# Moving the on-chip start addresses of x, h and the split weights within a 512-byte unit

**Profiler page.** One profiled execution on the slowest core, in us unless ns is written; L12 is line 12 of the kernel. 1 busy time (PEld: TensorE's weight loads), 2 busy tenths in 40 slices (PEclk: granted clock), 3 DMA queues, 4 the chain that ended last, 5 costly groups with the idle time before them and its releaser, 6 DMA issues.

```text
span 1357.4 us, 25706 instructions
## 1 busy us (share of the span) xinstructions
PE 1345.2 (99%) x9552; PEld 1128.8 (83%) x9552; DVE 742.9 (55%) x1103; ACT 606.8 (45%) x1137; POOL 394.2 (29%) x303
## 2 busy tenths in 40 slices
PE   8999999999999999999999999999999999999998
PEld 7999878888888888888888888888888888888886
DVE  7888845533333333333333333344777777776766
ACT  8899942211111111121121121122677777777765
POOL 9899741101001001011011011011354344344332
PEclk9999999999999999999999999999999999999999
DMA  8778521101101101101101101011000000000011
GB/s 283 260 263 283 183 79 39 39 17 45 40 16 39 39 15 39 39 15 39 39 15 41 44 30 46 16 39 39 0 23 23 0 24 23 0 23 0 24 47 71
DMA packets 36426, 79.41 MB, mean 59 GB/s; under 512 B 4000, under 2 KB 4128, under 8 KB 36384
## 3 DMA queue, kind: packets, MB, share of 16 engines
q1 hardware_dynamic: 36240, 78.88, 17.5%
q10 hardware_dynamic: 144, 0.00, 0.0%
HBM read 69.38 MB, written 4.77 MB: 55 GB/s over the span
## 4 chain that ended last, share of the span: by engine, by line
PE 96%; POOL 1%; DVE 1%; issue 1%; ACT 0%; DVEq 0%; POOLq 0%
PE ps L1106 43%; PE ps L1119 43%; PE ps L1007 3%; PE ps L1046 3%; PE ps L1083 2%; PE ps L1075 2%; POOL r_sc L408 1%; PE ps L1035 1%; PE ps L1096 0%; DVE h_ang L919 0%; POOL x_lo L413 0%; DVE acc L976 0%; PE ps L987 0%; DVE h_ang L924 0%; DVE k_mix L772 0%
## 5 line engine op out<-in xcount | busy, mean ns | idle before, releaser
L1119 PE MATMUL ps<-h_hi,w_split 128*128 128x512 f32 x1728 | 578.7, 389 | 1.5 <-DVE h_lo L929 1.5
L1106 PE MATMUL ps<-x_hi,w_split 128*128 (+1 forms) x1728 | 578.4, 389 | 1.0 <-issue 1.0
L603 ACT ACTIVATE h_hi<-ps 128x512 fp32r<-128x512 f32 x192 | 114.9, 598 | 621.8 <-PE ps L1106 621.8
L845 DVE SCALAR_TENSOR_TENSOR h_lo<-ps,h_hi 128x512 fp32r<-128x512 f32 x192 | 132.7, 691 | 463.2 <-ACT h_hi L603 463.2
L1119 PEld LDWEIGHTS ps<-h_hi,w_split 128*128 128x128 f32 x1728 | 324.3, 188 | 69.8 <-DVE h_lo L929 2.3
L1106 PEld LDWEIGHTS ps<-x_hi,w_split 128*128 128x128 f32 x1728 | 324.4, 188 | 68.8 <-issue 1.4
L1106 PE MATMUL ps<-x_lo,w_split 128*128 (+1 forms) x864 | 336.1, 389 | 0.0
L1119 PE MATMUL ps<-h_lo,w_split 128*128 128x512 f32 x864 | 336.1, 389 | 0.0
L434 POOL TENSOR_TENSOR w_split<-w_raw,w_split 128x512 f32 (+1 forms) x72 | 105.1, 1462 | 683.0 <-ACT w_split L575 683.0
L471 POOL TENSOR_TENSOR h_lo<-h_ang,h_hi 128x512 fp32r<-128x512 f32 x94 | 122.3, 1301 | 247.7 <-ACT h_hi L656 247.7
L1119 PEld LDWEIGHTS ps<-h_lo,w_split 128*128 128x128 f32 x864 | 162.2, 188 | 33.6
(11 more groups left out here) (81 smaller groups left out, 979.0 us busy)
## 6 DMA issues: line engine op xcount, KB each, us to landing
rk<-rk_groups SPq DMA_DIRECT2D x23, 1280.0 KB, 6.2
p_bc<-p_rows SPq DMA_DIRECT2D x48, 256.0 KB, 3.1
w_raw<-w_up SPq DMA_DIRECT2D x12, 768.0 KB, 4.9
w_raw<-w_dn SPq DMA_DIRECT2D x12, 768.0 KB, 5.4
vv<-v_groups SPq DMA_DIRECT2D x24, 256.0 KB, 3.3
out<-acc SPq DMA_DIRECT2D x5, 768.0 KB, 3.8
x_lo<-y_sb SPq DMA_DIRECT2D x36, 96.0 KB, 2.7
rk<-rk_groups SPq DMA_DIRECT2D x1, 768.0 KB, 4.7
```

Of the source, the lines that this page charges most:

```text
L603: nc.scalar.activation(h_hi[k % HB][:, :], ps[:, k % 2, :], ACT.Relu).then_inc(relu_hi, 1)
L845: nc.vector.scalar_tensor_tensor(h_lo[k % HB][:, :], ps[:, k % 2, :], 0.0, h_hi[k % HB][:, :].bitcast(F32), ALU.max, ALU.subtract).then_in ...
L1106: last = nc.tensor.matmul(ps[:, k % 2, :], up(parity, w, i, k % FT), x[:, i, ds(col, TB)], start=i == 0 and n == 0, stop=i == KT - 1 and n ...
L1119: last = nc.tensor.matmul(ps_acc[half][:, m, :], down(parity, w, ft, m), h[k % HB][:, :], start=ft == 0 and n == 0, stop=ft == FT - 1 and ...
```

**Starting point.**

- time before, median of 3 runs: 1358.5 us (1358.22 to 1362.63)
- the profiled execution's own time: 1359.15 us
- its span: 1357.4 us
- PE busy (matmul): 1345.2 us, 99%
- PEld busy (weight load): 1128.8 us, 83%
- DVE busy: 742.9 us, 55%
- ACT busy: 606.8 us, 45%
- POOL busy: 394.2 us, 29%
- granted TensorE clock: 1.00 over the span

**Reference program.**

```python
# _attn_ref: r, k, v [4, 8, 768, 48]
for t in range(S):
    kt, vt, rt = (k[:, :, t], v[:, :, t], r[:, :, t])
    cur = np.einsum('bhd,bhe->bhde', u[None] * kt, vt)
    y[:, :, t] = np.einsum('bhd,bhde->bhe', rt, state + cur)
    state = w[None, :, :, None] * state + np.einsum('bhd,bhe->bhde', kt, vt)

# _moe_ref: x [3072, 384], w1 [4, 384, 1024], w2 [4, 1024, 384]
p = domain_probs / (domain_probs.sum(-1, keepdims=True) + 1e-09)
for e in range(E):
    h = np.maximum(x @ w1[e], 0.0)
    out += p[:, e:e + 1] * (h @ w2[e])

# _moe2_ref: w_in [384, 2048], w_out [2048, 384]
h = x @ w_in
g = h * np.cos(h)
return (g @ w_out).astype(np.float32)
```

**Modification.** The one-column tile half_pi, 32 bytes with its rounding, moves from the front of the space to its end. The space begins at 128 modulo 512 bytes of a partition, so x_hi and x_lo, which began at 160 modulo 512, now begin at 128. Ahead of the rings (r_sc and k_sc, later h_hi and h_lo) the address is rounded up to a multiple of 512, so these and w_split, acc and the attention's tiles behind them move from 160 to 0 modulo 512. The tiles between x and the rings (w_raw, p_bc, h_raw, h_ang, y_sb, k_mix, a_half) go to 128 modulo 512 with x, as do the two buffers of rk that lie inside x. The instructions are the same.

```diff
@@ -103,7 +103,6 @@
-        half_pi = sb("half_pi", [128, 1])
         behind_first = [at[0] + (k * N + TB) * 4 for k in range(KT)]
         x_hi = sb("x_hi", [128, KT, N], F32R)
         x_lo = sb("x_lo", [128, KT, N], F32R)
@@ -120,6 +119,7 @@
         at[0] += TB * 4
 
 
+        at[0] = (at[0] + 511) // 512 * 512
         rings = at[0]
         r_sc = [sb(f"r_sc{i}", [128, B, 2, C // 2]) for i in range(RING)]
         k_sc = [sb(f"k_sc{i}", [128, B, C]) for i in range(RING)]
@@ -157,6 +157,7 @@
         p_sb = sb("p_sb", [128, E, N // 128])
         at[0] = max(at[0], end)
         round_sb = sb("round_sb", [128, 1])
+        half_pi = sb("half_pi", [128, 1])
         assert max(at[0], end) <= nc.sbuf_usable_end, (at[0], end, nc.sbuf_usable_end)
```

**Forecast.** The prediction took TensorE to bound the kernel from 205 to 1340 us. From 1358.5 us it took 17 us, a quarter of a 69 us matmul surplus, with attention at zero, to reach 1341 us, between 1296 and 1363.

**Outcome.** The kernel now needs 1.7% more time.

The changed kernel takes 1384.38 us (median of 4 runs, 1381.33 to 1387.83) against 1359.15 us for the kernel before (median of 4 runs, 1358.22 to 1362.63): the ratio is 1.0173, 95% interval 1.0157 to 1.019. It is slower by about 25 us, outside the range that was given.

The account below looks back on a forecast made before the run.

Parts of the forecast that it names:

- TensorE bounds the stage: From 205 to 1340 us TensorE is busy for all 1135.00 us; addresses act only through how fast it reads operands.
- Each matmul carries 13.3 ns, 32 cycles, beyond its 512 columns: Matmul lines L1106 and L1119: 226.7 ns against 213.3; 5184 matmuls make 69 us, at most down to 1289.5 us.
- The surplus comes from the start at 160: Matmul operand reads: a stream from 160 touches 17 units of 128 bytes, from 128 or 0 16; weight changes the alternative.
- 544 being 17 x 32: Matmul streams: 544 cycles for 512 columns, read as 17 units of 32 columns (128 bytes) in place of 16.
- The likeliest case: Matmul lines L1106 and L1119: a quarter of the surplus gained, 17 us, giving 1341 us; faster had 0.48.
- The strongest way to the other side: L1119, h and weights both at 0: same-unit reads collide, 2592 matmuls lose 4 ns each, 10 us, 1369 us; slower 0.19.
- The attention part: Ahead of the matmul stage, its rings also move; effect left at zero.
- The forecast's sum: Whole kernel: 1358.5 us less 17 us, a quarter of the 69 us matmul surplus, gives 1341 us.
- its rival: L1119: h and weights, both at 0, collide when reading the same unit; 10 us lost, 1369 us; slower 0.19.

**Why the prediction was wrong.**

The main cause of the measured outcome: the change took the streamed operand x and the weights out of the same place. Before, x, h and the split weights all began at 160 modulo 512 bytes; after, x begins at 128 and the weights at 0. The trace lists the load of the next weights (188 ns) while the 512 columns before it still stream, and with the two operands 128 bytes apart the matmuls follow each other more slowly: nine matmuls on x take 2095.8 ns in place of 2040.0, and the first five of the nine on h behind them are late too, 2064.2 ns for these nine. Over 288 tiles this is 16.1 + 7.0 = 23.0 us of the 25 us. With half_pi moved but the rounding left out, so that all begin at 128, the kernel took 1360.72 us against 1361.55 for the kernel before beside it, ratio 0.9991 (0.9979 to 1.0002).

Point by point:

- TensorE bounds the stage, and addresses can act on it only through how fast it reads its operands: right. TensorE is busy for all of the 1135 us in both kernels, and the loss is in the distance from matmul to matmul.
- Each matmul carries 13.3 ns, 32 cycles, beyond its 512 columns, and this is the most that better places can give, 69 us: as a bound it was not contradicted, but no placement that was tried gave any of it. The two other placements without a penalty, all at 128 and x at 256 with the rest at 0, have the same 226.7 ns. The surplus is not a matter of any start that was tried.
- The surplus comes from the start at 160, since a stream from there touches 17 units of 128 bytes and one from 128 or 0 touches 16: this step failed. It rested on 544 being 17 x 32, a match of two numbers with no second row behind it. With everything at 128 the pace stayed at 226.7 ns, and in the changed kernel itself the last four of the nine matmuls on h, which now begins at 0, are at 226.7 as well.
- The likeliest case is a quarter of the surplus, 17 us, gained: this step rested on the one before and fell with it. The sign was wrong.
- The strongest way to the other side: h and the weights, both at 0, collide, 4 ns for each of 2592 matmuls, 10 us. That two operands slow each other by their places was the right family, with the pair the wrong way round: the same place is free, different places cost. Exchanging the roles shows it: with h at 128 and x and the weights at 0, the nine on h take 2095.8 ns and those on x 2064.1, and the kernel 1381.9 us. The price was also too small: 6.2 ns for each matmul on x and 2.7 on h, 23 us together. The 4 ns came from no row, and the 1369 us that they led to lay above the forecast's own range, which ended at 1363 though a slower kernel had a chance of 0.19.
- The attention part is left at zero: not contradicted. The feed-forward part began 1.9 us later in the changed kernel, but with x left at 160 and everything from the rings on at 0, it began only 0.4 us later than before (174.79 against 174.43 us), so the new places of the rings do not explain it; what does stays open.

The forecast's sum looked at each address alone (which unit does it begin in?) and not at what the change did to the pair that is read together; only its rival looked at a pair. That x went to 128 and the weights to 0 stood in the diff; before, they were equal. The change broke this relation, and the sum did not price it.

What the runs show of the relation, and what they don't. Placing the weights at 128 with x and h at 0 makes both lines slow (2091.4 ns each, 1390.26 us), so it is not enough that x and h lie in the same place: the weights' place counts. x at 160 is free with the weights at 160 and costs 63.3 ns for nine with h and the weights at 0. x at 256 with h and the weights at 0 is free, so the distance seems to count modulo 256 bytes; this is the one placement that shows it. At a distance of 64 bytes (1379.58 us) the larger price, 45.8 ns for nine, falls on the line whose own distance is zero. So the price is that of the loop as a whole, and a rule for one matmul from its two addresses would be wrong. That the read of the weights and the read of the stream hold each other up would explain why their relative place matters, but it is argued, and it does not say why a distance of 64 bytes slows the other line more: no run took the weight loads away or counted such stalls.

The SBUF page of the Trainium skill ("SBUF — State Buffer", section "A bandwidth-pool intuition that's wrong (but worth ruling out)") gives TensorE a second, independent read port for the weights. If nothing but the ports mattered, the relative place of the two operands would cost nothing. The measurement decides: with equal instructions, a matmul takes 226.7 ns where the starts agree and 232.4 with the weights 128 bytes off. Whether the two reads meet behind separate ports, no run here shows.

**What to carry to other kernels.**

Where TensorE is the bound and every matmul loads weights of its own, place the streamed operands and the weights at the same start modulo 256 bytes of a partition (modulo 512 is the safer form, as a single placement showed that 256 bytes apart is free); in this kernel being off by 64 to 160 bytes cost 1.4 to 2.2%, and where the common start lay (160, 128 or 0) cost nothing. A small tile in front of large ones is harmless as long as it shifts all of them together; rounding only some of them up is what breaks it. A shift like this shows in no instruction count, no wait and hardly in a busy share (TensorE is at 99% before and after). It shows in the listed mean of a matmul (389 and 396 ns on x_hi) and best in the distance from one start to the next: compare that over one period of the loop.

**What the runs showed of the hardware that was not expected.**

- The time of a matmul of 512 fp32r columns with its own weights depends on where its operands lie: 226.7 ns in three placements, and on average up to 233.7 (2103.3 over nine, x at 160 and the weights at 0). The period of the effect is 256 bytes as far as tried: x at 64, 128 or 160 bytes from the weights costs, at 256 it does not.
- The effect has a memory. After nine matmuls on x that begins 128 bytes off, the five starts of the next nine, whose operands agree, are still late by up to 9.2 ns; after x at 160 it is only the first, and after x 64 bytes off none of the nine settles (224.2 to 235.8 ns). With only the weights 128 bytes off the slow starts have a period of their own, seven matmuls.
- The pace did not change with the other engines' load: 230.9 ns a matmul in the changed kernel both with VectorE at 37% and at 71% busy.
